# Fused attention and two-layer feed-forward kernel: both heads' last scores as row tiles, another order of TensorE's work in a slot, copies moved between VectorE and ScalarE, and a later schedule of the second layer's weights

**Trace summary.** One profiled execution on the slowest core, in us unless ns is written; L12 is line 12 of the kernel. 1 busy time (PEld: TensorE's weight loads), 2 busy tenths in 40 slices (PEclk: granted clock), 3 DMA queues, 4 the chain that ended last, 5 costly groups with the idle time before them and its releaser, 6 DMA issues.

```text
span 1301.6 us, 25695 instructions
## 1 busy us (share of the span) xinstructions
PE 1247.7 (96%) x9808; PEld 1098.7 (84%) x9808; DVE 847.0 (65%) x1615; ACT 631.8 (49%) x1185; POOL 518.6 (40%) x582
## 2 busy tenths in 40 slices
PE   5899999999999979999999999999999999999998
PEld 4777777777777759999999999988999999999997
DVE  2788888888888858877777777896343434343432
ACT  3776767777777635544434444555232323232322
POOL 5676777777777436411111111674111111111110
PEclk9999999999999999999999999999999999999999
DMA  3323222422222113100000000331000000000000
GB/s 91 81 68 107 56 57 59 122 73 58 57 56 56 53 33 98 49 1 1 0 0 0 0 0 0 92 111 41 1 26 1 24 0 24 0 14 10 6 19 25
DMA packets 85915, 51.07 MB, mean 39 GB/s; under 512 B 40512, under 2 KB 75328, under 8 KB 85824
## 3 DMA queue, kind: packets, MB, share of 16 engines
q1 hardware_dynamic: 85824, 49.82, 14.3%
HBM read 45.09 MB, written 4.72 MB: 38 GB/s over the span
## 4 chain that ended last, share of the span: by engine, by line
PE 51%; DVE 7%; POOL 2%; issue 1%; ACT 1%; POOLq 0%; ACTq 0%; DVEq 0%
PE y_ps L871 26%; PE h_ps L848 25%; DVE act_out L1035 3%; POOL arg L825 1%; DVE act_out L1042 1%; DVE act_out L1028 1%; DVE act_out L1050 1%; DVE arg L1017 1%; POOL w_in_late_lo L810 1%; POOL w_out_late_lo L810 0%; ACT act_out L938 0%; ACT g_hi L955 0%; ACT x_hi L992 0%; ACT w_in_late_hi L982 0%; ACT act_out L941 0%
## 5 line engine op out<-in xcount | busy, mean ns | idle before, releaser
L611 DVE TENSOR_SCALAR_CACHE_REDUCE probs<-score_ps 128x1152 f32<-128x1152 f32 x144 | 190.4, 1356 | 52.6 <-PE score_ps L406 52.4
L955 ACT ACTIVATE g_hi<-act_out 128x384 fp32r<-128x384 f32 x192 | 100.9, 525 | 244.3 <-DVE act_out L1050 203.4
L348 POOL TENSOR_SCALAR probs<-probs,exp_inv 128x1152 f32<-128x1152 f32 x144 | 175.6, 1232 | 106.5 <-DVE exp_inv L603 105.9
L1022 DVE TENSOR_SCALAR arg<-h_ps 128x384 f32<-128x384 f32 x96 | 53.5, 558 | 235.8 <-PE h_ps L848 235.8
L848 PE MATMUL h_ps<-x_hi,w_in_late_lo 128*128 128x384 f32 x576 | 193.4, 336 | 0.0
L848 PE MATMUL h_ps<-x_hi,w_in_late_hi 128*128 128x384 f32 x576 | 193.2, 335 | 0.0
L848 PE MATMUL h_ps<-x_lo,w_in_late_hi 128*128 128x384 f32 x576 | 192.9, 335 | 0.0
L566 ACT ACTIVATE probs<-probs,neg_max 128x1152 f32<-128x1152 f32 x144 | 180.6, 1256 | 21.0 <-DVE probs L611 20.9
L825 POOL TENSOR_SCALAR act_out<-act_out 128x384 f32<-128x384 f32 x96 | 51.2, 533 | 342.5 <-ACT act_out L947 342.4
L825 POOL TENSOR_SCALAR arg<-arg 128x384 f32<-128x384 f32 x96 | 63.5, 662 | 260.9 <-DVE arg L1017 260.9
L448 PEld LDWEIGHTS ring_ps<-ident,probs 64*128 64x128 f32 x2592 | 120.5, 140 | 54.4 <-issue 28.3
(11 more groups left out here) (90 smaller groups left out, 2878.1 us busy)
## 6 DMA issues: line engine op xcount, KB each, us to landing
k_raw<-in_k_dram SPq DMA_DIRECT2D x32, 288.0 KB, 4.2
v_raw<-in_v_dram SPq DMA_DIRECT2D x32, 288.0 KB, 3.1
q_raw<-in_q_dram SPq DMA_DIRECT2D x32, 256.0 KB, 3.7
stage<-in_moe_w_in_dram SPq DMA_DIRECT2D x32, 256.0 KB, 2.7
stage<-in_moe_w_out_dram SPq DMA_DIRECT2D x32, 256.0 KB, 2.7
out_dram<-stage SPq DMA_DIRECT2D x12, 192.0 KB, 2.2
out_dram<-stage SPq DMA_DIRECT2D x12, 128.0 KB, 2.3
q_raw<-in_q_dram SPq DMA_DIRECT2D x32, 32.0 KB, 3.6
```

Source lines behind the costliest of these rows:

```text
L348: nc.gpsimd.tensor_scalar(probs[:, r, hd, :], probs[:, r, hd, :], exp_inv[:, r, hd:hd + 1], 1.0, ALU.mult, ALU.mult).then_inc(probs_made, 1)
L611: nc.vector.tensor_scalar(probs[:, r, hd, :], score_ps[:, FROM + hd * S:FROM + (hd + 1) * S], -SCORE_SCALE, None, ALU.mult, ALU.min, accum ...
L955: nc.scalar.activation(g_hi[:, j % HR, :], act_out[:, j % HR, :], ACT.Copy)\
```

**Starting point.**

- median of 3 runs: 1303.23 us
- profiled execution, its time: 1303.44 us
- span of the profile: 1301.6 us
- mean granted TensorE clock: 0.994
- PE busy: 1247.7 us (96%)
- DVE busy: 847.0 us (65%)
- ACT busy: 631.8 us (49%)
- POOL busy: 518.6 us (40%)

**Reference program.**

```python
# q, k, v: (4, 8, 1152, 64) f32; two feed-forward layers over 2304 tokens
q_pool = q.reshape(B, H, S // 2, 2, D).mean(axis=3)          # 576 queries a head
scores = scale * np.matmul(q_pool, k.transpose(0, 1, 3, 2))
scores = scores - np.max(scores, axis=-1, keepdims=True)
attn = np.exp(scores)
attn = attn / (np.sum(attn, axis=-1, keepdims=True) + 1e-09)
x = np.matmul(attn, v)         # then transposed to (2304, 512)
h = x @ w_in;  x = (h * np.cos(h)) @ w_out                   # layer 0, d_ff 2048
h = x @ w_in2; x = np.where(h > 0, h, exp(min(h, 0)) - 1) @ w_out2   # layer 1
```

**Patch.** In the mixed slot the scores become eighteen matmuls of 64 rows, one head's and the other's in turn, that add into the same PSUM columns; they stand between the transposes instead of behind them, and the next pair's q is transposed among them. VectorE drains the mixed scores in two parts (columns 768 to 1152 first) and takes the minimum of both; ScalarE's exponential of the mixed tile moves into the next slot. In the other slots the scores begin after the first head's transposes alone, and TensorE waits only for the first head's probabilities before those. ScalarE takes over the first part of each weighted sum (between its two exponentials) and two of the ring copies of a pair; VectorE takes over one k copy. In the feed-forward part, each of the second layer's weight tiles is split later: two slots ahead of its use for w_in, three for w_out.

```diff
 def by_act(e):
     if e[0] == "big":
-        return e[2] == 1 and ((e[1] + LAG) % SLOTS != MIX or e[3] == 0)
-    return e[0] in ("rest", "k", "q")
+        i = (e[1] + LAG) % SLOTS
+        if i == MIX or i == 0 and e[2] == 0:
+            return e[3] == 1
+        return e[2] == 1
+    if e[0] == "o":
+        return e[3] == 0
+    return e[0] in ("rest", "q") or e[0] == "k" and e[2] > 0
 # TensorE, waits ahead of a slot's scores
-                        if n:
-                            pe.wait_ge(scores_drained, PASSED[n - 1])
+                    if i == 0 and n:
+                        pe.wait_ge(mix_first_drained, p)
+                    elif n:
+                        pe.wait_ge(scores_drained, PASSED[n - 1])
 # TensorE, slots 0 to 3: double_slot
-                        pe.wait_ge(probs_made, PASSED[n])
+                        pe.wait_ge(probs_made, PASSED[n] - heads_of(n) + 1)
                         turn_big(n, 0)
+                    if scored:
+                        scores_begin(p, i)
+                        for w in range(3):
+                            score(p, i, 0, 0, w)
+                            score(p, i, 1, 2, w)
+                        if i == 0 and p:
+                            pe.wait_ge(scores_drained, PASSED[p * SLOTS - 1])
+                        score(p, i, 1, 1, 0)
+                    if turned:
                         turn_rest(n, 0)
...
+                def mix_slot(p):
...
+                        turn_big(n, 0)
+                    if scored:
+                        scores_begin(p, MIX)
+                        score(p, MIX, 1, 1, 0)
+                    if turned:
+                        turn_rest(n, 0)
...
+                    if turned:
+                        turn_big(n, 1)
+                    if scored:
+                        score(p, MIX, 0, 0, 2).then_inc(mix_left[0], 1)
+                        pe.wait_ge(mix_left[2], p + 1)
+                        score(p, MIX, 1, 2, 0)
+                    for e in prep:
+                        turn_input(e, 0)
...
+                        score(p, MIX, 1, 2, 2).then_inc(mix_first_made, 1)
...
+                    for e in prep:
+                        turn_input(e, 1)
+                    if scored:
+                        pe.wait_ge(mix_left[0], p + 1)
+                        score(p, MIX, 1, 0, 0)
+                        score(p, MIX, 0, 1, 2).then_inc(scores_made[0], 1)
+                        score(p, MIX, 1, 0, 1)
+                        score(p, MIX, 1, 0, 2).then_inc(scores_made[1], 1)
 # ScalarE
+                    late = i == 0 and exists(p - 1)
                     for e in entries(p, i):
+                        if late and (e[0] == "o" or e[0] == "big" and e[2] == 1):
+                            exps(n - 1, 0)
+                            late = False
...
+                    if exists(p) and i != MIX:
+                        exps(n, 0)
+                    for e in entries(p, i):
+                        if e[0] == "o" and by_act(e):
+                            first_sum_copy(e)
+                    if exists(p) and i != MIX:
+                        exps(n, 1)
 # VectorE
                     if exists(p):
-                        for hd in range(heads_of(n)):
-                            drain(n, hd)
+                        if i == MIX:
+                            drain_mix(n)
+                        else:
+                            drain(n, 0)
+                            if i == 0:
+                                guard()
+                            drain(n, 1)
 # second layer's weights
+            AHEAD = 2
-                due = [(FT + at - 1, "in")] if 1 <= at <= FT else []
-                return due + ([(FT + at - FLAG - 1, "out")] if FLAG + 1 <= at <= FT + FLAG else [])
+                due = [(at + AHEAD, "in")] if FT <= at + AHEAD < 2 * FT else []
+                return due + ([(at, "out")] if FT <= at < 2 * FT else [])
```

More of the change, by code:

```diff
@@ L139, in attention_moe_kernel @@
             exp_inv = sb("exp_inv", [P, SETS, 2])
+            mix_min = sb("mix_min", [P, 2])
             probs_t = sb("probs_t", [P, KT, 2, SQ])
@@ L151, in attention_moe_kernel @@
             split_made = sem("split_made")
-            scores_made = sem("scores_made")
+            scores_made = [sem("scores_made_0"), sem("scores_made_1")]
             shared_bank_left = sem("shared_bank_left")
+            mix_left = [sem(f"mix_left_{b}") for b in range(3)]
+            mix_first_made = sem("mix_first_made")
+            mix_first_drained = sem("mix_first_drained")
+            mix_max_made = sem("mix_max_made")
             rest_half_made = sem("rest_half_made")
@@ L166, in attention_moe_kernel @@
             FROM = 5 * BANK // 2 - S
+            FIRST = [(0, BANK - FROM), (BANK - FROM, 2 * BANK - FROM), (2 * BANK - FROM, S)]
+            SECOND = [(S - end, S - begin) for begin, end in reversed(FIRST)]
+            OPENS = (0, 1, 0)
             TILES = PAIRS * SLOTS
@@ L355, in split @@
                     cols = prep_cols(e)
-                    at_least(pool, scores_made, SLOTS * (p - 1))
+                    for hd in range(2):
+                        at_least(pool, scores_made[hd], SLOTS * (p - 1))
                     wait_taken(pool, e)
@@ L386, in _ @@
                 pe.wait_ge(ident_made, 2)
-                def scores(p, i, part):
-                    n = p * SLOTS + i
[L391 to L395, removed]
-                        if n:
-                            pe.wait_ge(scores_drained, PASSED[n - 1])
[L399 to L443, removed]
@@ new lines, in score @@
+                def score(p, i, hd, b, w):
+                    of, by = [(q_hi, k_hi), (q_hi, k_lo), (q_lo, k_hi)][w]
+                    rows = slice(hd * HALF, (hd + 1) * HALF)
+                    begin, end = (FIRST if hd == 0 and i != MIX else SECOND)[b]
+                    at = FROM + (0 if hd == 0 and i != MIX else S)
+                    opens, closes = w == 0, w == 2
+                    if i == MIX:
+                        opens, closes = opens and hd == OPENS[b], closes and hd != OPENS[b]
+                    return nc.tensor.matmul(score_ps[:, at + begin:at + end], of[rows, p % 2, i * P:(i + 1) * P],
+                                            by[rows, p % 2, begin:end], start=opens, stop=closes)
@@ L466, in turn_rest @@
                     if half == 0:
+                        pe.wait_ge(probs_made, PASSED[n])
                         wait_bank_free(pe, e)
@@ L512, in weighted, with double_slot @@
                     last.then_inc(bank_filled, 1)
-                def slot(p, i):
+                def double_slot(p, i):
                     n = p * SLOTS + i - LAG
                     prep = [e for e in entries(p, i) if e[0] in ("k", "q")]
-                    turned = 0 <= n < TILES
+                    turned, scored = 0 <= n < TILES, exists(p)
                     if turned:
-                        pe.wait_ge(probs_made, PASSED[n])
+                        pe.wait_ge(probs_made, PASSED[n] - heads_of(n) + 1)
@@ L520, in slot @@
                         turn_big(n, 0)
+                    if scored:
[7 more added lines that the diff above has]
+                    if turned:
                         turn_rest(n, 0)
-                    if exists(p):
-                        scores(p, i, 0)
+                    if scored:
+                        score(p, i, 0, 2, 0)
@@ L524, in slot @@
                     if turned:
                         turn_rest(n, 1)
[L526 to L529, removed]
+                    if scored:
+                        score(p, i, 0, 2, 1)
+                        score(p, i, 0, 2, 2).then_inc(shared_bank_left, 1)
+                        score(p, i, 1, 1, 1)
                     for e in prep:
                         turn_input(e, 0)
-                    if exists(p):
-                        scores(p, i, 2)
+                    if scored:
+                        score(p, i, 1, 1, 2)
+                        score(p, i, 0, 1, 0)
@@ L534, in slot @@
                     for e in prep:
                         turn_input(e, 1)
-                    if exists(p):
-                        scores(p, i, 3)
-                    if i != MIX and turned and heads_of(n) == 2:
+                    if scored:
+                        score(p, i, 0, 1, 1)
+                        pe.wait_ge(shared_bank_left, p * FULL + i + 1)
+                        score(p, i, 1, 0, 0)
+                        score(p, i, 1, 0, 1)
+                        score(p, i, 0, 1, 2).then_inc(scores_made[0], 1)
+                        score(p, i, 1, 0, 2).then_inc(scores_made[1], 1)
@@ L539, in slot @@
+                    if turned and heads_of(n) == 2:
                         turn_big(n, 1)
@@ L542, in slot @@
                             weighted(e)
+                def mix_slot(p):
+                    n = p * SLOTS + MIX - LAG
+                    prep = [e for e in entries(p, MIX) if e[0] in ("k", "q")]
```

(115 more changed lines are left out.)

17 lines of the change are left out of this document (10 added, 7 removed).

**Outcome.** New time over old: 0.9983, so close to no change.

The changed kernel takes 1301.28 us (median of 12 runs, 1298.68 to 1303.17) against 1303.34 us (12 runs) for the kernel before: a ratio of 0.9983 with a 95% interval of 0.9975 to 0.9991. It is faster by 2.1 us; 15 us were forecast.

A forecast was written before the change was run, and what follows sets the result against it. TensorE was taken to bound attention; 1.4 less 0.8 plus 0.2, or 0.8 us for each of 16 pairs, gives 13 us, plus 2 us from feed-forward weights: 1288 us, range 1275 to 1302.

The forecast's parts named there:

- The mixed slot falls from 4.89 to about 3.5 us: Attention, mixed slot: transposes placed among the scores remove about 1.1 us, row tiles sharing the array another 0.3.
- 0.8 us a pair comes back, all of it a wait in front of slot 1: Slot 0 to 1: late mixed exponential, summed behind the first drain, makes TensorE wait 0.6 us or more; 0.8 counted.
- The relief of VectorE buys 0.1 us in each other slot: Attention, other slots: VectorE loses about 1.5 us a pair, buying perhaps 0.1 us in each; 0.2 in the sum.
- Feed-forward, 2 us: Layer 0's last block: TensorE lacks 3.5 of 70 us during second-layer weight splitting; moving the splits to layer 1 wins 2 us.
- The way named as the strongest to a slower kernel: Attention: late mixed exponential and ring banks ScalarE frees hold TensorE 1.7 us a pair, about 1306 us; chance of slower 0.10.

**Why the prediction was right in direction and wrong in size.**

The kernel became 2.1 us faster (ratio 0.9983, 0.9975 to 0.9991); the prediction was 15 us, 13 from attention and 2 from the feed-forward weights. The main cause of the measured outcome is that attention won nothing. Rewriting the mixed slot saves 1.55 us a pair of heads in that slot (4.89 to 3.34), and slot 0 behind it loses 1.52 us (5.37 to 6.89), as its own work on TensorE got longer and slot 1 then waits for the late mixed probabilities. Slots 1 to 3 lose 0.23 us together, because the new order of TensorE's work makes it wait for its own transposes. With the two halves of those transposes moved apart, and nothing else, the changed kernel took 1288.5 us instead of 1301.3. The gain that is left comes from splitting the second layer's weights later: 4.7 us in the traces, and 5.6 us measured with that schedule alone.

**The mixed slot falls from 4.89 to about 3.5 us: right.** It fell to 3.34. With the old mixed slot put back into the changed kernel it took 4.92 us. The prediction's reading was that the 1.33 us tail, four lone transposes and a wait of 0.62 us for ScalarE's copy, would vanish among the scores, and that 0.3 us more would come from work that shares the array. The sum of the two is confirmed, the split between them isn't. The Trainium skill's page "TensorEngine Tiling (Array Packing)", section "Key Properties", says that a change of tiling mode drains TensorE. The old mixed slot, with its matmuls of 128 rows between transposes of 64, is the slower one (4.92 against 3.34 us), which fits, and no run here isolates that drain.

**0.8 us a pair comes back, all of it a wait in front of slot 1: the wait was right, and a term beside it was left out; it is the first failed step.** The prediction had the late exponential's sum behind slot 0's first drain, GpSimd's 1.23 us behind that, and slot 1 waiting 0.6 us or more. The trace shows that very wait, 0.70 us. With GpSimd's work on the mixed tile left out, the kernel took 1292.3 us, 9.0 less. With the inverse moved ahead of the drain it took 1296.5, 4.8 less, the rest being given to slot 1's scores, which wait for the second drain. In both of these kernels slot 0 took 6.12 us. So the wait is worth 0.77 us of slot 0, close to the 0.8 forecast, and the other 0.75 us (5.37 to 6.12) is a term that the prediction put at nothing: slot 0's own work on TensorE became longer. From the first score to the transposes behind the scores it was 2.10 us before (240.31 to 242.41) and is 2.79 now (242.62 to 245.41). The prediction took the start of the first drain, 2.87 us into the slot, over from the old trace; it is now at 3.78. Two things hold the scores, and both come from the drain of the mixed scores, which now ends in slot 0: TensorE waits for the drain itself (5.5 us in 15 waits, once a pair), and its transposes of k wait for a ring bank that VectorE copies only behind that drain (the copy ends at 244.27, they start at 244.41). With the old mixed slot and the new order of slots 0 to 3 kept, the same stretch was 2.43 us (244.39 to 246.82) and slot 0 took 5.68 us, so the mixed slot's own bill in slot 0 is 1.21 us (0.77 for the wait and 0.44 for the longer work), and 0.31 us is that of the new order and the moved copies.

**The relief of VectorE buys 0.1 us in each other slot: wrong, and the second failed step.** VectorE was relieved, by about 1.9 us a pair where the prediction had 1.5, and slots 1 to 3 still became 0.23 us longer in sum. The new order of TensorE's work put a wait into them that the prediction did not look for. The short transposes of the ninth key tile come in two halves that write one PSUM bank, the second waiting for a semaphore of the first. Before, six score matmuls stood between them; now it is one of 256 columns. TensorE's waits for its own transposes went from 3.1 to 14.2 us, 61 of them, and to 0.4 us when three more matmuls were put between the halves; that kernel took 1288.5 us, 12.8 us less than the changed one, and slots 1 to 3 fell by 0.22 us each. In sum they are then 0.42 us shorter than in the kernel before, so a gain of the size that the prediction gave to the relief was there and hidden by the wait; whether VectorE's relief or the new order brings it, no run separates. The same page of the Trainium skill, in "Gotcha 1: PSUM Pressure", says that different row tiles cannot access one PSUM bank at the same time and that software has to see to it. The semaphore serves that, and the trace gives it a price: with too little between the halves, some 0.23 us each time (14.2 us over 61).

**Feed-forward, 2 us: right in mechanism, under-sized; it is the third failed step, of size alone.** The prediction took the lack of 3.5 us in a 70 us window of layer 0's last block, and counted 2 us as won. That window ended too early: from 870 to 890 us TensorE lacked another 3.85 of 20 us, and both windows are now full (69.99 of 70, 20.00 of 20). Up to layer 1's second product the feed-forward part won 7.4 us; from there on it lost 2.7, with TensorE granted only 0.57 of its clock for 6.7 us behind a wait of 3.90 us for ScalarE's copy of x. The net is 4.7 us in the traces and 5.6 measured. What the schedule relieved is VectorE beside the splitting: one of its instructions took 1466 ns there and 565 ns elsewhere. That GpSimd's or ScalarE's splitting slows it is the reading of these two numbers; no run takes one of the two away.

The way named as the strongest to a slower kernel was 1.7 us a pair held by the late exponential and by ring banks that ScalarE frees. It came close: slots 0 to 3 together lost 1.75 us. The late exponential was in it (0.77 us). The bank that holds slot 0 is one that VectorE frees late, and the wait of TensorE for itself was not in it. By the prediction's own terms a loss of 1.7 instead of 0.8 gives 1.4 less 1.7 plus 0.2, or 0.1 us a pair slower, and with the 2 us of the weights about 1303 us, not the 1306 that it named.

What stays open: why the separated halves won 2.4 us more than three slots explain (2.6 us are there in the first 54 us of the two traces, where the granted clock differs too), and what slows VectorE beside the splitting. A kernel with both mends, halves apart and inverse first, wasn't tried.

**What to carry to other kernels.**

When work that filled a slow stretch is moved, recompute every hand-over in the stretch that follows with the new start times; here the drain's start was taken from the old trace, 2.87 us into the slot where it became 3.78, and with it 0.75 us a pair of longer work stayed out of the sum. When a lack is read from a window, take the window to the end of the stretch: here the last 20 us of the block held as much as the 70 before. When an engine's instructions are reordered, list its waits on its own semaphores and count what stands between the two ends: a pair of dependent halves needs enough work between them, and reordering took it away without any other engine being concerned. And measure the parts of a mixed change apart: the smallest edit here carried more than the whole gain.

**What the runs showed of the hardware.**

- A semaphore from one TensorE transpose to another of the other row tile, with one 64-row matmul of 256 columns between, costs TensorE about 0.23 us (14.2 us in 61 waits ahead of weight loads), and nearly nothing (0.4 us in all) with four score matmuls between.
- The place of one VectorE copy of 0.69 us ahead of a drain, where it had to wait for TensorE, cost 8.5 us in the whole kernel (1313.96 against 1305.42 us in two runs that differ only in this), of which hardly any is its own duration.
- One VectorE instruction on 128x384 f32 from SBUF to SBUF took 1466 ns on average from 820 to 890 us, where GpSimd was busy for 47.1 of 70 us, and 565 ns from 550 to 820 us of the same execution, where GpSimd was busy for 44.2 of 270 us.
- Behind a wait of 3.90 us TensorE's granted clock was 0.57 for 6.7 us, and its matmuls of 512 columns took 0.63 us instead of 0.39.
